# A fused linear-attention and two-layer feed-forward kernel: the order of work in the first two attention rounds, the pace of the early loads and the number of start-up products

**Trace summary.** One profiled execution on the slowest core, in us unless ns is written; L12 is line 12 of the kernel. 1 busy time (PEld: TensorE's weight loads), 2 busy tenths in 40 slices (PEclk: granted clock), 3 DMA queues, 4 the chain that ended last, 5 costly groups with the idle time before them and its releaser, 6 DMA issues.

```text
span 848.6 us, 19091 instructions
## 1 busy us (share of the span) xinstructions
PE 837.8 (99%) x8235; PEld 669.3 (79%) x8235; DVE 503.7 (59%) x673; ACT 343.7 (41%) x678; POOL 54.8 (6%) x46
## 2 busy tenths in 40 slices
PE   9979999999999999999999999999999999999998
PEld 5646878778778778788888888888888888888886
DVE  7878989889889889882355533433433433433332
ACT  2546455353453452551445423333333323323222
POOL 1110101101201201200000000000000000000000
PEclk9999999999999999999999999999999999999999
DMA  9664305135045044104002001001000000000001
GB/s 330 218 217 111 90 32 120 36 85 120 27 95 118 28 97 90 34 25 185 3 1 111 1 1 39 1 0 38 1 1 37 1 1 37 0 0 37 0 0 38
DMA packets 12271, 51.03 MB, mean 60 GB/s; under 512 B 1856, under 2 KB 1984, under 8 KB 10464
## 3 DMA queue, kind: packets, MB, share of 16 engines
q1 hardware_dynamic: 11904, 48.83, 19.7%
q10 hardware_dynamic: 288, 1.05, 0.3%
HBM read 45.16 MB, written 4.72 MB: 59 GB/s over the span
## 4 chain that ended last, share of the span: by engine, by line
PE 95%; DVE 3%; issue 1%; ACT 1%; DVEq 0%; ACTq 0%
PE bank L733 24%; PE bank L941 23%; PE bank L746 12%; PE bank L963 11%; PE HB L963 8%; PE PT L963 4%; PE HB L309 3%; PE bank L815 2%; PE HB L330 2%; DVE X L537 1%; PE PT L364 1%; PE HB L364 1%; PE bank L916 1%; PE HB L319 1%; PE PT L354 1%
## 5 line engine op out<-in xcount | busy, mean ns | idle before, releaser
L1148 DVE SCALAR_TENSOR_TENSOR graw<-gt,bank 128x512 f32<-128x512 f32 x95 | 65.4, 688 | 169.2 <-ACT gt L1051 169.2
L1051 ACT ACTIVATE gt<-bank 128x512 f32<-128x512 f32 x95 | 56.8, 598 | 179.2 <-PE bank L941 179.2
L733 PE MATMUL bank<-xh,w12h 128*128 128x512 f32 x288 | 115.0, 399 | 0.0
L733 PE MATMUL bank<-xh,w12l 128*128 128x512 f32 x288 | 114.3, 397 | 0.0
L733 PE MATMUL bank<-xl,w12h 128*128 128x512 f32 x288 | 113.7, 395 | 0.0
L941 PE MATMUL bank<-zh,wih 128*128 128x512 f32 x288 | 112.0, 389 | 0.0
L941 PE MATMUL bank<-zl,wih 128*128 128x512 f32 x288 | 112.0, 389 | 0.0
L941 PE MATMUL bank<-zh,wil 128*128 128x512 f32 x288 | 112.0, 389 | 0.0
L1150 DVE TENSOR_TENSOR gl<-graw,gh 128x512 fp32r<-128x512 f32 x95 | 65.8, 693 | 66.4 <-ACT gh L1055 66.4
L1055 ACT ACTIVATE gh<-graw 128x512 fp32r<-128x512 f32 x95 | 60.1, 632 | 72.1 <-DVE graw L1148 72.1
L779 ACT ACTIVATE abh<-ab 128x512 fp32r<-128x512 f32 x48 | 30.4, 634 | 114.5 <-DVE ab L773 114.5
(11 more groups left out here) (138 smaller groups left out, 1437.4 us busy)
## 6 DMA issues: line engine op xcount, KB each, us to landing
nrk<-in_rk SPq DMA_DIRECT2D x11, 768.0 KB, 7.1
X<-in_rkT SPq DMA_DIRECT2D x20, 384.0 KB, 6.7
nv<-in_vp SPq DMA_DIRECT2D x12, 512.0 KB, 3.8
out_y<-osb SPq DMA_DIRECT2D x18, 256.0 KB, 2.1
W<-in_wT SPq DMA_DIRECT2D x22, 192.0 KB, 3.4
w<-in_w3T SPq DMA_DIRECT2D x8, 512.0 KB, 10.7
w12raw<-in_w SPq DMA_DIRECT2D x3, 1024.0 KB, 8.1
wiraw<-in_w_in SPq DMA_DIRECT2D x1, 3072.0 KB, 10.5
```

The source lines that it names most:

```text
L733: last = nc.tensor.matmul((pa if kind == "a" else pb)[:, :], lhs, (xh, xl, xh)[part][par][:, kk, :], start=(i == 0), stop=(i == UP // 2 - 1))
L1051: nc.scalar.activation(gt[:], hb[f % 2][:, :], ACT.Relu, bias=3.0).then_inc(act_t, 1)
L1148: nc.vector.scalar_tensor_tensor(graw[:], gt[:], 6.0, hb[f % 2][:, :], ALU.min, ALU.mult).then_inc(dve_g, 1)
```

**Starting point.**

| what | value |
|---|---|
| time, median of 3 runs | 850.42 us (850.16 to 850.42) |
| profiled execution: its time / its span | 850.36 us / 848.6 us |
| PE busy | 837.8 us (99%) |
| DVE busy | 503.7 us (59%) |
| ACT busy | 343.7 us (41%) |
| POOL busy | 54.8 us (6%) |
| PE busy from 40 to 50 us | 7.38 us of 10 |
| PE busy from 50 to 60 us | 8.23 us of 10 |
| PE busy from 60 to 70 us | 9.34 us of 10 |
| PE busy from 140 to 845 us | 704.46 us of 705 |
| w12 loads issued (3 of 1 MB) | from 49.26 us |
| start-up products on zeros | nine, 18 records, from 1.43 us |

**Reference program.**

```python
# r, k, v, w: (4, 8, 768, 48), u: (8, 48)
for t in range(S):
    cur = einsum('bhd,bhe->bhde', u[None] * kt, vt)          # the bonus of the own step
    y[:, :, t] = einsum('bhd,bhde->bhe', rt, state + cur)
    state = wt[:, :, :, None] * state + einsum('bhd,bhe->bhde', kt, vt)
x = y.transpose(0, 2, 1, 3).reshape(3072, 384)
h = ((x @ w1) * (x @ w2)) @ w3 @ w_out       # w1, w2 384x1024, w3 1024x1024, w_out 1024x384
z = h
g = z @ w_in                                  # 384x2048
return (g * clip(g + 3, 0, 6) / 6) @ w_out2   # 2048x384
```

**Modification.** In rounds 0 and 1 VectorE makes the new state, the block products, the bonus sum, the first updates and the first scores of the next round without waiting for y to end; the bonus sum now comes before the updates. GpSimd does its first multiplication for the bonus already in slot 2. ScalarE makes four (round 0) or eight (round 1) of the 16 diagonals in slot 0 and the rest in slot 1; the low parts of x are taken in slot 7, ahead of the copies, and the next score blocks wait for them. The folds are reordered and 35 instead of 39 lie in rounds 0 and 1. The w12 loads are spread among the others, and seven products on zeros stand at the start instead of nine.

```diff
--- before.py
+++ after.py
@@ -42,9 +42,11 @@
 LAST_DOWN = [("d", f, i) for f in range(KF - LAG, KF) for i in range(DOWN)]
 FOLD = [("fold", it, jt) for it in range(KF) for jt in range(KF)]
 
+FOLD[8:24] = FOLD[8:13] + FOLD[16:22] + FOLD[13:16] + FOLD[22:24]
+
 
 FOLD_EARLY = 13
-FOLD_BEHIND = ((2, 2, 2, 2, 1, 2, 2, 3, 2), (3, 2, 2, 2, 1, 2, 2, 3, 3))
+FOLD_BEHIND = ((2, 2, 2, 2, 1, 2, 3, 2, 1), (3, 2, 2, 2, 1, 2, 3, 2, 1))
 FOLD_LATE = FOLD_EARLY + sum(sum(x) for x in FOLD_BEHIND)
 
 FF1_WEIGHT = (2.9, 3.4, 3.1, 3.3, 2.3, 2.6, 0.8, 2.6, 3.8)
@@ -263,6 +265,8 @@
 
     EARLY = 2 * NG
 
+    EAGER = (4, 8)
+
     KEPT = ROUNDS - NG
 
 
@@ -380,6 +384,8 @@
         if slot == 0:
             pe.wait_ge(dve_R, 2 * n + 1)
             pe.wait_ge(act_R, 2 * n + 1)
+            if 0 < n <= NG:
+                pe.wait_ge(act_xl, 2 * n)
             pe_blocks(pe)
             if n == 0:
                 pe_first_coef(pe)
@@ -403,7 +409,7 @@
         elif slot == 6:
             pe.wait_ge(pe_turn, n + 1)
             pe_y(pe, n, g, 1)
-        elif slot == 8 and n < EARLY:
+        elif slot == (7 if n < NG else 8) and n < EARLY:
             pe_x_rest(pe, n, g, n // NG % 2)
 
 
@@ -453,7 +459,7 @@
         nc.scalar.activation(coef[:], pb[:, 0:2 * Q], ACT.Copy).then_inc(act_coef, 1)
 
 
-    def diagonals(act, n, o):
+    def diagonals(act, n, columns):
         if n == 0:
             act.wait_ge(setup_pool, 1)
         if n:
@@ -461,7 +467,7 @@
             act.wait_ge(dve_dg, n)
         else:
             act.wait_ge(act_coef, 1)
-        for j in range(o * Q, (o + 1) * Q):
+        for j in columns:
             last = nc.scalar.activation(Dg[:, j, :], diag[:], ACT.Copy, scale=coef[:, j:j + 1])
         last.then_inc(act_dg, 1)
 
@@ -490,11 +496,14 @@
             nc.scalar.activation(AS[:], HB[:].rearrange("s o (q t) -> s (o q) t", t=HALF), ACT.Copy).then_inc(act_A, 1)
             if n == 0:
                 act_first_coef(act)
+            if n < NG:
+                diagonals(act, n, range(0, EAGER[n]))
         elif slot == 1:
             copies(act, n, 2)
-            diagonals(act, n, 0)
+            diagonals(act, n, range(EAGER[n], 2 * Q) if n < NG else range(0, Q))
         elif slot == 2:
-            diagonals(act, n, 1)
+            if n >= NG:
+                diagonals(act, n, range(Q, 2 * Q))
             if n + 1 < ROUNDS:
                 square(act, n + 1)
         elif slot == 3:
@@ -509,11 +518,16 @@
         elif slot == 6:
             x_hi(0, PT)
             x_hi(1, HB[:, 0])
+        elif slot == 7 and n < NG:
+            x_rest(0, PT)
+            x_rest(1, HB[:, 0])
+            copies(act, n + 1, 1)
         elif slot == 8 and n + 1 < ROUNDS:
-            if n < EARLY:
+            if NG <= n < EARLY:
                 x_rest(0, PT)
                 x_rest(1, HB[:, 0])
-            copies(act, n + 1, 1)
+            if n >= NG:
+                copies(act, n + 1, 1)
 
 
     class Link:
@@ -581,7 +595,8 @@
             ln.inc(nc.vector.tensor_tensor(dec[:], mid[:], by_block(1), ALU.mult))
 
         def new_state():
-            e.wait_ge(pe_Y, n + 1)
+            if n >= NG:
+                e.wait_ge(pe_Y, n + 1)
             ln.wait()
             nc.vector.tensor_tensor(state[:, g], halves(1), dec[:], ALU.add).then_inc(dve_st, 1)
 
@@ -673,6 +688,8 @@
             middle_state()
         elif slot == 5 and n < NG:
             left_of_first_state()
+            new_state()
+            block_products()
         elif slot == 5 and ahead:
             pair_products(n + 1)
             if n > NG:
@@ -681,24 +698,31 @@
             if n >= EARLY:
                 x_lo(0, PT)
                 x_lo(1, HB[:, 0])
-            if n < KEPT:
+            if n < NG:
+                bonus(n + 1)
+                first_updates(n + 1)
+                first_scores(n + 1)
+            elif n < KEPT:
                 new_state()
-            if ahead and n <= NG:
+            if n == NG:
                 block_products()
         elif slot == 8 and ahead:
-            first_updates(n + 1)
-            first_scores(n + 1)
-            bonus(n + 1)
+            if n >= NG:
+                first_updates(n + 1)
+                first_scores(n + 1)
+                bonus(n + 1)
 
 
     def pool_round(e, lp, n, g, slot):
 
-        def bonus_terms(m):
+        def bonus_r_u(m):
             e.wait_ge(rk_in, 16 * m)
             ruk = nrk[:, 0]
             lp.inc(nc.gpsimd.tensor_tensor(ruk, ruk, ub[:].unsqueeze(2).to_broadcast([P, 2, GB, PAIRS * D]), ALU.mult))
+
+        def bonus_terms(m):
             lp.wait()
-            ruk = ruk.rearrange("t o b c -> t (o b c)")
+            ruk = nrk[:, 0].rearrange("t o b c -> t (o b c)")
             nc.gpsimd.tensor_tensor(ruk, nrk[:, 1].rearrange("t o b c -> t (o b c)"), ruk, ALU.mult).then_inc(pool_ruk, 1)
 
         if slot == 2 and n >= NG:
@@ -708,8 +732,13 @@
             nc.gpsimd.tensor_tensor(dec[:], state[:, g],
                                     spread(PROD[HALF][:].rearrange("p (q j) -> p q j", j=2)[:, :, 0], 2 * HD),
                                     ALU.mult).then_inc(pool_dec, 1)
+        elif slot == 2:
+            e.wait_ge(pe_L, 2 * n + 2)
+            bonus_r_u(n + 1)
         elif slot == 5 and n + 1 < ROUNDS:
             e.wait_ge(dve_t4, n + 2)
+            if n >= NG:
+                bonus_r_u(n + 1)
             bonus_terms(n + 1)
 
 
@@ -875,18 +904,21 @@
         sync.dma_start(ub[:].rearrange("p o c -> p (o c)"), u.partition_broadcast(P)).then_inc(u_in, 16)
         load_x(sync, 1)
         load_w(sync, 1)
+        load_rk(sync, 1)
         w3_load(sync, 3)
         w3_load(sync, 4)
-        load_rk(sync, 1)
         for it in range(5, KF):
             w3_load(sync, it)
+
         load_v(sync, 1)
+        w12_load(sync, 0)
         load_w(sync, 2)
+        w12_load(sync, 1)
+        sync.wait_ge(w12_in[1], 16)
         load_x(sync, 2)
         load_rk(sync, 2)
         sync.wait_ge(pe_L, 2 * NG)
-        for kk in range(KD):
-            w12_load(sync, kk)
+        w12_load(sync, 2)
         load_v(sync, 2)
         for n in range(3, ROUNDS):
             load_w(sync, n)
@@ -912,7 +944,7 @@
     def _(pe):
 
         pe.wait_ge(dve_zeros, 1)
-        for i in range(9):
+        for i in range(7):
             nc.tensor.matmul(pa[:, 0:DM], zeros[:, 0:P], zeros[:], start=True, stop=True)
         for kind, it, jt in FOLD[:FOLD_EARLY]:
             pe_fold(pe, it, jt)
```

**After the run.** Run time went up by 0.53%.

The changed kernel takes 855.09 us (median of 6 runs, 854.15 to 856.02) against 850.42 us (849.75 to 850.94): ratio 1.0053, 95% interval 1.0043 to 1.0063. It is 4.7 us slower; forecast was 3.2 us faster. The profiled execution took 855.15 us with a span of 852.2 us, 3.6 us more than the span before.

The account below looks back on a forecast made before the run. TensorE or VectorE holds the first 76 us, then TensorE never stops (busy 837.8 of 848.6 us). Gains of 1.0 (zeros), 0.9 (bonus) and 1.5 us (issue gaps), less 0.2, made 3.2 us: 847.2 us, range 845.6 to 849.2.

Parts of the forecast that it names:

- change no sum: Rounds 0 to 2: folds leaving rounds 0 and 1, counted as four, are done in round 2 with total work unchanged.
- The issue gaps: TensorE's idle 1.5 and 0.7 us inside y of round 1; pacing the w12 loads should win 1.5 us.
- The products on zeros: Kernel start: two products fewer are worth 1.2 us on TensorE, of which about 1.0 us was expected as gain.
- The 0.2 us put down for the low parts of x: Score blocks of the next round: waiting for the low parts of x was expected to cost 0.2 us.
- The bonus out of the stretch between the two score steps: VectorE between the score steps: 0.94 us leaves, so TensorE's 1.8 us wait becomes about 0.9, a gain of 0.9 us.
- The early state: End of round 1: VectorE no longer waits 4.03 us for y and reaches round 2 some 3 to 4 us sooner.

**Why the prediction was wrong.**

**The folds, the main cause.** The prediction said that the folds moved from rounds 0 and 1 to round 2 "change no sum". This is the step that failed most, and moving them is the main cause of the loss. With the folds alone moved and reordered, the kernel before became slower by 0.40% (854.23 us beside 851.33 us). With nothing but their numbers put back, the changed kernel lost 0.14% instead of 0.53% (851.98 us), which is some 3.3 of its 4.5 to 4.7 us.

How they cost it is seen best where they were moved alone, with a granted clock of 1.00. Three of 64 folds were moved, at 0.65 us each (13 of them took 8.4 us at the start), so TensorE has 1.9 us less to do in two rounds in which it waits for VectorE. Work taken out of a wait becomes idle time: the waits for the first scaled keys rose from 0.5 to 2.5 us, by 0.64 us behind the one fold that left round 0 and by 1.34 us behind the two that left round 1. The folds then have to be done in round 2, where TensorE has next to no idle time, and there they shift everything behind them. The feed-forward layer forms two products a and b on TensorE, and VectorE multiplies them into ab. The third b ends later, its ab then stands in VectorE's list behind the first updates and the scaled keys of the next round, and TensorE waits 1.3 us for it. 2.0 + 1.3 us, less small changes of other waits, make the 2.9 us that the waits rose by. The prediction had the total of the work right and overlooked that filler has a value only where something else is waited for; it also miscounted three folds as four.

In the changed kernel the path is in part another one. The wait for ab is the same 1.3 us and goes when the folds are put back. The waits for the scaled keys hardly show it (0.9 and 0.7 us, beside 0.5 and 1.8 us before), because TensorE reaches round 2 after VectorE is ready. Another part can go with TensorE's clock. The span times one minus the mean granted clock, an estimate of what the clock can have cost a run at most, is 1.7 us in the median for the kernel before, 4.3 us for the changed kernel and 3.0 us for the changed kernel with the folds back, so up to 1.3 us came back that way. In the changed kernel without the wait that holds back the loads of round 2, the waits for the scaled keys do show it: with the folds back they fell from 2.3 to 0.7 us, the wait for ab went, and the profiled span fell by 3.4 us (0.27% by the ratios of all runs). How these parts add up inside the whole change is not shown one by one.

**The issue gaps.** The prediction put them at 2.2 us, tied both to the w12 loads and expected pacing to bring them to 0.7 us. Instead they grew to 3.6 us in y of round 1 and two of 0.6 to 0.7 us elsewhere. The second of the two gaps before, 0.7 us at 60.5 us, stood with a DMA share of 0.00: no load was in flight at it. And the long one went with a price that the prediction didn't have at all: the granted clock was at half for 6.8 us in and behind it, and two folds took 2.93 instead of 1.56 us. TensorE was at work for 5.7 us of that, so it lost about 2.8 us, an estimate. The Trainium skill, page TensorE: Matmul & The Clock Gate, Part 1, names two levels of this clock, 1.2 and 2.4 GHz; the trace agrees with granted clocks of 0.50 and 1.00. The pacing of the loads, meant in the prediction as the cure, made the gap longer: it lets r, k and rows of round 2 and the third w12 part leave together at 47.5 to 48.8 us, and TensorE reaches y at 53.5 instead of 55.3 us, but goes on only at 57.7 us where it went on at 57.2 us before. Without the wait behind the second w12 part the gap was 1.7 us and the kernel 0.25%, about 2 us, faster (853.48 us). The new loads in the kernel before cost nothing (849.79 beside 851.32 us), so they do harm only with the rest of the change.

**The products on zeros.** Expected 1.0 us. With nine products put back into the changed kernel its loss was 0.49% beside 0.53%, no difference that these intervals allow to see, and TensorE began the first score blocks of round 1 at 40.28 instead of 40.14 us: the folds begin sooner and then wait 0.4 us for w_out, and the blocks wait for VectorE. The kernel's time also has a part outside the span, and that part was 2.5 us with seven products and 1.7 us with nine, so 0.8 us of the loss of 4.7 us lie outside the span. The term of 1.0 us brought nothing that can be measured. The 0.2 us put down for the low parts of x didn't show either: TensorE has no wait for them.

**What held.** The bonus out of the stretch between the two score steps: the wait for the second scaled keys fell from 1.8 to 0.7 us, expected 0.9. The early state: VectorE made it without its wait of 4.03 us and had the scaled keys of round 2 ready at 64.9 instead of 67.5 us, 2.6 us sooner, expected 3 to 4. TensorE was not there to use it: it began those blocks at 67.9 us, before 67.8 us. With the folds back and the wait for the second w12 part gone the profiled span is 847.1 us, 1.5 us under that of before. That compares two single profiles, so it is a hint and no proof that the mechanism gives something; the part outside the span took 0.8 us of it back, and the median of that kernel, 850.04 us, is no different from the kernel before (ratio 1.0001).

**Left open.** What asks for TensorE's next instructions, and how long ahead, isn't seen. In the changed kernel one 16 KB packet of the instruction queue lies between 55 and 56 us, 2 us ahead of the restart. The gap moved to the second score blocks, 49 to 52 us, in the two runs in which the loads of round 2 were in flight there; but gaps of 0.6 to 0.7 us stand with an idle DMA in the kernel before and in the changed one, and in the kernel before TensorE went on at 57.2 us while the engines were full until 58 us. So full DMA engines are shown to go with the long gaps, not to be their cause. Nor is the gap shown to be what lowers the clock: half clock also stood where no gap came before it. Of the 4.7 us, 0.8 us are outside the span and at most some 2.6 us (4.3 less 1.7 us, the estimates above) go with the clock; that share isn't measured by itself.

**What to carry to other kernels.**

Before filler is moved to a later stage, look at what it fills: taken from a stage where its engine waits for another, it came back here as new idle time of its full length (2.0 us for three folds of 0.65 us) and once more as work in the stage that has no idle time to spare, and it can push a product behind a long block of another engine's list. Check a gap that the profile puts down to issue against the DMA share of the same microseconds, and price the granted clock behind it as well. Compare whole times and not spans only when start-up work is changed.

**What the runs showed of the hardware.**

- Gaps of TensorE in y or in the score blocks were followed by a granted clock of 0.50 (half clock), but its length doesn't go by the gap alone: gaps of 1.7, 2.1, 2.5 and 2.7 us by 3.4 us of it, gaps of 2.6, 3.1, 3.6 and 3.75 us by 6.8 us. A gap of 1.5 us with the folds back and one wait for a load gone, and gaps of 1.5 and 0.7 us in the profiled run of the kernel before, left the clock at 1.00.
- Half clock also stood without such a gap: with the folds back and one wait for a load gone, for 3.4 us from 20.9 us, though TensorE had had no wait since 1.4 us. 42 of 50 runs of the kernel before had a mean granted clock under 1.00.
- The long gap moves with the traffic: in y at 54 to 58 us, or inside the score blocks at 49 to 52 us when the loads of round 2 are in flight there.
- DMA engines shown as full moved 150 to 190 GB/s while r, k and rows of round 2 were loaded, and over 400 GB/s with the w12 parts.
- The time outside the span was 1.7 to 1.8 us in every run of the kernels with nine products on zeros, and 2.5 to 2.8 us in the median with seven (single runs 1.7 to 3.0 us). Why, no run shows.
